# Windowed attention in units of two head pairs, with 64-row score matmuls, normalisation on GpSimd and weight casts on ScalarE

### Which function is being tuned?

```python
scores = np.matmul(q, k.transpose(0, 1, 3, 2)) / np.sqrt(D)      # [2, 8, 768, 768]
keep = (pos[None, :] < 4) | ((rel >= 0) & (rel < 128))            # rel = query - key
a = np.exp(scores - max); a = a / (sum + 1e-9)                    # over kept keys
x = (a @ v), heads side by side                                   # [1536, 512]

h = x @ w_in                                                      # 512 -> 2048
g = (a0 + a1*h + a2*h*h + a3*h*h*h) / (1 + |b0|*|h| + |b1|*h*h + 1e-6)
x = g @ w_out                                                     # 2048 -> 512

expert = argmax(x @ w_gate); gate = softmax(x @ w_gate)[expert]
out = gate * (relu(x @ w1[expert]) @ w2[expert])                  # first 384 rows of each expert
```

### What was edited?

Attention goes in 14 units of two head pairs. The key tile has no zero half: each head's scores are a matmul with 64 contracted rows and 244 columns, and the two heads of a pair write to different PSUM banks. VectorE still takes maximum and reciprocal of the sum, GpSimd multiplies by it in four instructions for each unit, and VectorE instead of ScalarE copies the turned probabilities out of PSUM. The 244 keys are cut in two of 122 for the turn and the value matmuls. ScalarE casts the high part of the weights; the chunks are ordered by the dense step that needs them first, 14 are handled in attention and 18 in dense steps, one each, and each dense step waits for its own chunk. The tail of batch 0's second group moves into the dense steps of batch 1. PSUM banks are dealt out anew, and the zeros written to the output come from a small tile. Without the parts that only rename banks and semaphore counts:

```diff
-KB = KC - P
+KH = KC // 2
 TILES = -(-S // QT)
 STEPS = TILES * PAIRS
+UNITS = STEPS // 2
...
-W_EARLY = 20
+W_EARLY = UNITS
+W_ORDER = sorted(range(2 * FB), key=lambda c: (c - LEAD, 1) if c < FB else (c - FB - 0.5, 0))
+W_POS = {c: i for i, c in enumerate(W_ORDER)}
 SUMS_AT = -(-GT // QT)
+HALF = 256
...
-    kt, _, kt_end = place("kt", [P, 2, PAIRS, 2, KC], fp32, arena)
+    kt, _, at = place("kt", [P, 2, PAIRS, KC], fp32, arena)
+    prob, _, kt_end = place("prob", [P, 2, 4, KC], fp32, at)
     vt, _, at = place("vt", [P, 2, 2, DM], fp32, kt_end)
-    prob, _, at = place("prob", [P, 3, 2, KC], fp32, at)
-    qt, qt_at, at = place("qt", [P, 2, PAIRS, QT], fp32, at)
-    prob_t, _, at = place("prob_t", [P, 2, 4, QT], fp32, at)
-    stage, stage_at, at = place("stage", [P, STAGES, CHUNK], fp32, at)
+    prob_t, _, at = place("prob_t", [P, 4, 4, QT], fp32, at)
...
+    def unit_scores(v):
+        return banks[0:QT, 2 * (v % 2):2 * (v % 2) + 2, :].rearrange("q h (p c) -> q h p c", c=HALF)[:, :, :, 0:KC]
+    def hidden_bank(b, i):
+        return bank[3] if b == 0 and i == 3 else bank[i % 3]
+    TAIL_BANK = (bank[3], bank[7])
+    DOWN_BANK = (bank[4], bank[5], bank[6])
...
         def weight_low(i):
-            dst = slice(i * CHUNK, (i + 1) * CHUNK)
+            c = W_ORDER[i]
+            dst = slice(c * CHUNK, (c + 1) * CHUNK)
             pool.wait_ge(split_hi, i + 1)
             nc.gpsimd.tensor_tensor(w_lo[:, dst], stage[:, i % STAGES, :], w_hi[:, dst], ALU.subtract).then_inc(split_lo, 1)
-        for i in range(W_EARLY):
-            weight_low(i)
         for b in range(B):
+            def normalize(v):
+                pool.wait_ge(inv_ready, b * UNITS + (v + 1))
+                for j in range(4):
+                    last = nc.gpsimd.tensor_scalar(prob[0:QT, v % 2, j], prob[0:QT, v % 2, j], row_inv[0:QT, v % 2, j:j + 1],
+                                                   1.0, ALU.mult, ALU.mult)
+                last.then_inc(p_ready, 1)
+            for v in range(UNITS):
+                normalize(v)
+                if b == 0:
+                    weight_low(v)
...
-            def scores(b, s):
-                t, r = divmod(s, PAIRS)
-                if r == 0:
+            def mask(b, v):
+                t = v // 2
+                if b == 0 and v % 2 == 0:
+                    pe.wait_ge(c_made, MASK_OF[t] + 1)
+                if v >= 2:
+                    pe.wait_ge(exp_ready, b * UNITS + (v - 1))
+                elif b > 0:
+                    pe.wait_ge(num2_ready, b * HSTEPS)
+                    if v == 1:
+                        pe.wait_ge(gates_in, (b - 1) * GROUPS + 1)
+                for h in range(2):
+                    mm(unit_scores(v)[:, h], ident_b[0:QT, 0:QT],
+                       masks[:, MASK_OF[t]:MASK_OF[t] + 1].broadcast_to([QT, 2, KC]), True, False)
+            def scores(b, v):
+                t, w = divmod(v, 2)
+                if w == 0:
                     cnt = (TILES + 1 - t % 2) // 2
-                    pe.wait_ge(kq_in[t % 2], b * (cnt * 48) + (t // 2 + 1) * 48)
+                    pe.wait_ge(kq_in[t % 2], b * (cnt * 32) + (t // 2 + 1) * 32)
                     pe.wait_ge(q_scaled, b * TILES + (t + 1))
-                    if b == 0:
-                        pe.wait_ge(c_made, MASK_OF[t] + 1)
-                if s >= 2:
-                    pe.wait_ge(exp_ready, b * STEPS + (s - 1))
-                elif b > 0:
-                    pe.wait_ge(num2_ready, b * HSTEPS)
-                dst = bank[s % 2][0:QT, 0:2 * KC].rearrange("p (h c) -> p h c", h=2)
-                mm(dst, ident_b[0:QT, 0:QT], masks[:, MASK_OF[t]:MASK_OF[t] + 1].broadcast_to([QT, 2, KC]), True, False)
-                mm(dst, qt[:, t % 2, r], kt[:, t % 2, r], False, True).then_inc(s_ready, 1)
+                for p in range(2):
+                    for h in range(2):
+                        half = slice(h * D, (h + 1) * D)
+                        last = mm(unit_scores(v)[:, h, p], qt[half, t % 2, 2 * w + p], kt[half, t % 2, 2 * w + p],
+                                  False, p == 1)
+                last.then_inc(s_ready, 1)
             def turn(s):
-                pe.wait_ge(p_ready, b * STEPS + (s + 1))
+                v, p = divmod(s, 2)
+                if p == 0:
+                    pe.wait_ge(p_ready, b * UNITS + (v + 1))
                 if s >= 2:
                     pe.wait_ge(pt_ready, b * STEPS + (s - 1))
-                elif b > 0 and s == 1:
+                elif b > 0 and s == 0:
                     pe.wait_ge(x2_ready, b * (GROUPS * GTILES))
                 for h in range(2):
-                    for k, w in enumerate((P, KB)):
+                    for k in range(2):
                         j = 2 * h + k
-                        last = nc.tensor.transpose(bank[2 + s % 2][0:w, j * QT:(j + 1) * QT],
-                                                   prob[0:QT, s % 3, h, k * P:k * P + w], ident[0:QT, 0:QT])
+                        last = nc.tensor.transpose(bank[4 + p][0:KH, j * QT:(j + 1) * QT],
+                                                   prob[0:QT, v % 2, 2 * h + p, k * KH:(k + 1) * KH], ident[0:QT, 0:QT])
                 last.then_inc(pt_psum, 1)
...
-                for k, w in enumerate((P, KB)):
+                for k in range(2):
                     for h in range(2):
-                        last = mm(bank[4 + t % 2][h * D:(h + 1) * D, r * QT:(r + 1) * QT],
-                                  vt[0:w, t % 2, k, (2 * r + h) * D:(2 * r + h + 1) * D],
-                                  prob_t[0:w, s % 2, 2 * h + k], k == 0, k == 1)
+                        last = mm(bank[6 + t % 2][h * D:(h + 1) * D, r * QT:(r + 1) * QT],
+                                  vt[0:KH, t % 2, k, (2 * r + h) * D:(2 * r + h + 1) * D],
+                                  prob_t[0:KH, s % 4, 2 * h + k], k == 0, k == 1)
                 last.then_inc(o_ready, 1)
...
-                    pe.wait_ge(split_lo, W_CHUNKS // 2)
-                    if b > 0:
-                        pe.wait_ge(gates_in, b * GROUPS)
-                if i >= 5:
+                if i < 2:
+                    pe.wait_ge(exp_ready, b * UNITS + (UNITS - 1))
+                if i >= 3 and not (b == 0 and i == 3):
                     pe.wait_ge(num2_ready, b * HSTEPS + (i - 2))
+                if b == 0 and i < FB:
+                    pe.wait_ge(split_lo, W_POS[f] + 1)
                 for k in range(KD):
-                    w = slice(k * FF + f * P, k * FF + (f + 1) * P)
+                    w = slice(f * CHUNK + k * P, f * CHUNK + (k + 1) * P)
                     x = (slice(None), k, slice(g * GT, (g + 1) * GT))
-                    last = three(hidden_bank(i)[:, 0:GT], (w_hi[:, w], w_lo[:, w]), (x_hi[x], x_lo[x]),
+                    last = three(hidden_bank(b, i)[:, 0:GT], (w_hi[:, w], w_lo[:, w]), (x_hi[x], x_lo[x]),
                                  k == 0, k == KD - 1)
                 last.then_inc(h_ready, 1)
...
-                    pe.wait_ge(split_lo, W_CHUNKS // 2 + (i + 1))
+                    pe.wait_ge(split_lo, W_POS[FB + f] + 1)
...
             if b == 0:
+                mask(b, 0)
                 scores(b, 0)
-                scores(b, 1)
-            for s in range(STEPS):
-                if s + 2 < STEPS:
-                    scores(b, s + 2)
-                else:
-                    hidden(s + 2 - STEPS)
-                turn(s)
-                if s >= 1:
-                    values(s - 1)
-                if b > 0 and 0 <= s - TAIL_ATT < TAIL:
-                    tail(b * GROUPS - 1, s - TAIL_ATT)
-            hidden(2)
-            values(STEPS - 1)
-            for i in range(3, LEAD):
-                hidden(i)
+            mask(b, 1)
+            scores(b, 1)
+            for v in range(UNITS + 2):
+                if 1 <= v <= UNITS:
+                    turn(2 * v - 2)
+                    turn(2 * v - 1)
+                if v + 2 < UNITS:
+                    mask(b, v + 2)
+                    scores(b, v + 2)
+                elif b == 0 or v <= UNITS:
+                    hidden(v + 2 - UNITS)
+                if v >= 2:
+                    values(2 * v - 4)
+                    values(2 * v - 3)
+            if b > 0:
+                tail(b * GROUPS - 1, 0)
+                hidden(3)
+            hidden(4)
             for i in range(LAG, HSTEPS + LAG):
                 if LEAD <= i < HSTEPS:
                     hidden(i)
                 elif i == HSTEPS + LAG - 2 and b + 1 < B:
+                    mask(b + 1, 0)
                     scores(b + 1, 0)
-                    scores(b + 1, 1)
                 down(i - LAG)
+                if b > 0 and 0 <= i - TAIL_ODD < TAIL:
+                    tail(b * GROUPS - 1, i - TAIL_ODD)
...
-            def out_of_psum(s):
-                act.wait_ge(pt_psum, b * STEPS + (s + 1))
-                if s >= 2:
-                    act.wait_ge(o_ready, b * STEPS + (s - 1))
```

(150 more changed lines are left out.)

51 lines of the change are left out of this document (26 added, 25 removed).

### Where does the old version spend its time?

One profiled execution on the slowest core, in us unless ns is written; L12 is line 12 of the kernel. 1 busy time (PEld: TensorE's weight loads), 2 busy tenths in 40 slices (PEclk: granted clock), 3 DMA queues, 4 the chain that ended last, 5 costly groups with the idle time before them and its releaser, 6 DMA issues.

```text
span 541.3 us, 7777 instructions
## 1 busy us (share of the span) xinstructions
PE 475.9 (88%) x2604; PEld 358.4 (66%) x2605; DVE 388.0 (72%) x932; ACT 271.2 (50%) x699; POOL 208.0 (38%) x207
## 2 busy tenths in 40 slices
PE   2968989688889899989997996999999999599693
PEld 1434548467678778875554585899988788466371
DVE  3968885999987787898689837777778789512240
ACT  1646664554546656556565745666565665201000
POOL 6323323777765555550000004555555554300100
PEclk9989999899999999999999997999999999979798
DMA  7557752121910104005345240000010000250000
GB/s 166 151 149 228 182 173 61 39 59 44 217 32 0 60 0 109 0 2 170 109 110 134 68 156 1 2 0 1 2 58 2 0 2 0 67 186 21 19 21 20
DMA packets 26904, 38.18 MB, mean 71 GB/s; under 512 B 2840, under 2 KB 15896, under 8 KB 26864
## 3 DMA queue, kind: packets, MB, share of 16 engines
q1 hardware_dynamic: 26384, 36.10, 24.5%
q0 software_dynamic: 480, 1.57, 0.9%
HBM read 30.59 MB, written 7.08 MB: 70 GB/s over the span
## 4 chain that ended last, share of the span: by engine, by line
DVE 38%; PE 38%; POOL 7%; ACT 7%; DMA 6%; issue 3%; SPq 1%; POOLq 0%; DVEq 0%; PEld 0%; ACTq 0%
PE bank L524 33%; DVE h_den L1117 7%; POOL h_den L456 6%; DVE h_den L1114 5%; DVE h_den L1123 3%; ACT h_inv L850 3%; DMA stage<-wh 3%; PE bank L564 3%; ACT h_inv L852 3%; DVE w_hi L1087 3%; DVE neg_max L1095 2%; DVE prob L1074 2%; DVE h_num L1129 2%; DVE h_num L1138 2%; DVE h_num L1136 2%
## 5 line engine op out<-in xcount | busy, mean ns | idle before, releaser
L456 POOL TENSOR_TENSOR h_den<-h_den,h_abs 128x384 f32<-128x384 f32 x64 | 84.1, 1314 | 199.1 <-DVE h_den L1123 199.1
L524 PE MATMUL bank<-w_hi,g_hi 128*128 128x512 f32 x192 | 79.5, 414 | 21.3 <-POOL g_lo L461 19.1
L524 PE MATMUL bank<-x_hi,w_hi 128*128 128x384 f32 x256 | 88.1, 344 | 0.0
L524 PE MATMUL bank<-x_hi,w_lo 128*128 128x384 f32 x256 | 86.3, 337 | 0.0
L524 PE MATMUL bank<-x_lo,w_hi 128*128 128x384 f32 x256 | 86.0, 336 | 0.0
L845 ACT CAST g_hi<-h_num 128x384 fp32r<-128x384 f32 x64 | 32.9, 514 | 93.8 <-DVE h_num L1129 85.2
L524 PE MATMUL bank<-w_hi,g_lo 128*128 128x512 f32 x192 | 77.2, 402 | 0.0
L524 PE MATMUL bank<-w_lo,g_hi 128*128 128x512 f32 x192 | 77.1, 401 | 0.0
L1114 DVE SCALAR_TENSOR_TENSOR h_den<-h_den,coef,h_inv 128x384 f32<-128x384 f32 x64 | 40.0, 624 | 40.0 <-ACT h_inv L852 39.7
L461 POOL TENSOR_TENSOR g_lo<-h_num,g_hi 128x384 fp32r<-128x384 f32 x64 | 64.6, 1009 | 8.0 <-ACT g_hi L845 7.7
L446 POOL TENSOR_TENSOR w_lo<-stage,w_hi 128x512 fp32r<-128x512 f32 x32 | 45.7, 1428 | 54.9 <-DVE w_hi L1087 54.9
(11 more groups left out here) (162 smaller groups left out, 807.3 us busy)
## 6 DMA issues: line engine op xcount, KB each, us to landing
stage<-wh SPq DMA_DIRECT2D x32, 256.0 KB, 3.8
kt<-kh SPq DMA_DIRECT2D x28, 244.0 KB, 5.0
vt<-vh SPq DMA_DIRECT2D x14, 256.0 KB
qt<-qh SPq DMA_DIRECT2D x14, 224.0 KB, 4.1
vt<-vh SPq DMA_DIRECT2D x14, 224.0 KB
result<-kt SPq DMA_DIRECT2D x1, 3072.0 KB, 17.4
x_dram<-x2s SPq DMA_DIRECT2D x12, 256.0 KB, 2.4
w1s<-w SPq DMA_DIRECT2D x1, 2048.0 KB, 8.0
```

The costliest lines, as they stand in the source:

```text
L456: nc.gpsimd.tensor_tensor(h_den[:, i % 2], h_den[:, i % 2], h_abs[:, i % 2], ALU.mult).then_inc(den_ready, 1)
L524: return nc.tensor.matmul(dst, lhsT, rhs, start=start, stop=stop)
```

### What were the times without the change?

| What | Before |
| --- | --- |
| median of 3 runs | 542.06 us (541.23 to 542.75) |
| span of the profiled execution | 541.3 us |
| TensorE matmul busy | 475.9 us (88%) |
| VectorE busy | 388.0 us (72%) |
| ScalarE busy | 271.2 us (50%) |
| GpSimd busy | 208.0 us (38%) |
| chain that ended last | VectorE 38%, TensorE 38%, GpSimd 7%, ScalarE 7%, DMA 6% |

### What happened to the run time?

The edit cost 29.6% of the run time.

The changed kernel takes 701.85 us (median of 4 runs, 701.09 to 702.75) against 541.64 us: ratio 1.2959, 95% interval 1.2903 to 1.3014, 160 us slower. It was forecast at 533 us.

What follows compares the result with a forecast made beforehand. TensorE was taken to pace attention, VectorE and weight transfers to delay batch 0, and a VectorE-GpSimd-ScalarE loop to bound dense steps. Terms -16, -7, +12, +3 and -1 us sum to -9: 533 us, range 520 to 547.

Steps and rivals of the forecast that it cites:

- the loop through GpSimd: Attention: GpSimd's 244-column multiplies, estimated at 0.5 us, hold units at 4.0 us in batch 0, 4.2 to 4.8 in batch 1.
- The compute part of the sum: Attention: -16 us in batch 0, -7 us in batch 1, and -1 us for the start without clearing the key tile.
- The forecast for batch 1: Attention of batch 1: units of 4.2 to 4.8 us, giving -7 us including the tail that leaves.
- the tail that leaves: Attention of batch 1: the tail moved out of it, counted within the -7 us without its own size.
- Score matmuls: Attention on TensorE: overlapping 64-row matmuls remove up to a third of a pair's 1.3 us, 0.4 us a pair.
- the two heads run side by side: Attention on TensorE: two heads' scores overlap if 64-row matmuls do, saving up to 0.4 us a pair.
- Dense steps with weights: Dense steps: the subtraction's collision stays, begins about 0.4 us later and falls in 18 steps instead of 12: +12 us.
- VectorE's cast was not on the dense path: Dense steps: the cast on VectorE was not on the path, the collision of GpSimd's subtraction was.
- The moved tail: Dense loop of batch 1: the tail moved there costs about +3 us.
- The way to the other side: Attention: 64-row matmuls do not overlap, GpSimd holds batch 0's old pace, only dense losses remain: 549 us; slower given 0.22.

### Why was the prediction wrong?

The main cause: the change made the attention's transfers slow and late at once, and every tile then waited for them. The new cut of the 244 keys made the value transfers 122 and 118 rows long, and these kept about 2 of the 16 DMA engines busy (a share of 0.13, 51 GB/s), so that keys and weight chunks behind them landed after 10.2 to 10.6 us. By the program, the longer pipeline of units also frees the value buffer later, and the sync engine, which issues in program order, stood at the wait for it with keys and chunks behind. With the value transfers cut into 128, 112 and 6 rows, and with keys and weight chunks issued ahead of that wait, the changed kernel took 528.0 us instead of 701.85. The row counts alone gave 101 us back (600.9 us), the order alone 105 us (596.3 us); they overlap, since a slow transfer is only waited for where it starts late.

The step that failed is the length of an attention unit (two head pairs) in the changed kernel. The prediction put units at 4.0 us in batch 0 and 4.2 to 4.8 us in batch 1, "held by the loop through GpSimd", for -16 us and -7 us. It summed the engines' instructions and took the transfers as they had been. In the trace of the changed kernel a tile of two units takes 24 us in batch 0, and only 10 of them are compute. But the cut of 244 keys into 122 + 122 rather than 128 + 116 is a change of two transfers, and the longer pipeline of units is a change of when the sync engine comes free. Measured were +77.6 us up to the first dense step and +61.6 us between the dense steps of the two batches. Nothing in the profile before gave a price for rows of 122; it did show that transfers matter here (weight chunks on the chain at 3% of the span), and that keys, values and weights are all issued by the sync engine.

- The row counts by themselves: the kernel before, with 122 + 6 and 106 + 6 rows instead of 128 and 112, took 635.1 us; with 120 + 8 and 105 + 7 it took 541.3 us; with 127 + 1 and 109 + 3 it took 759.7 us. The bad counts are those whose largest divisor up to 16 is small: 2 for 122 and 106, 1 for 127 and 109, but 15 for 120 and 105.
- The order: in the changed kernel the sync engine issued nothing for some 17 to 19 us in each tile that could not be issued in advance, at the values' wait with the next keys behind it (378 to 396 us is one such hole).
- The compute part of the sum was right in direction. With both causes mended the first dense step came 20.8 us earlier than before the change (73.2 against 94.0 us; forecast were -17), and the way to batch 1's first dense step was 16.4 us shorter, of which forecast were -7. A unit took 3.47 us on average in batch 0 against the 4.0 forecast, and 3.49 us in batch 1 against 4.2 to 4.8. The multiply on GpSimd took 0.468 us against the 0.5 forecast.
- What held a unit was not the loop through GpSimd even then: in attention of batch 0 with both causes mended (5 to 73 us), GpSimd's multiply has 8% of the chain, TensorE 40% and key transfers 22%.
- The forecast for batch 1 did not follow from its own rows: 2.08 us for a pair is 4.16 us for two, so units of 4.2 to 4.8 us would have gained nothing, and the -7 us rested on the tail that leaves, for which no row was given.
- Score matmuls: forecast was up to 0.4 us saved for a pair, measured 0.44 (0.98 to 0.54 us). The forecast took a third of 1.3 us, the sum of two overlapping records; the pair itself lasted 0.98 us, so the right size was partly luck. The reason given, that the two heads run side by side, was not borne out: with the heads' order changed so that neighbours share their rows the time was the same, 527.2 us.
- Dense steps with weights: forecast +12 us, measured +15.7. The step was right in kind (5.30 us; forecast were 5.5, measured without the change 5.22), the last chunks were missed: with one chunk handled in each step but two needed, the last ones are ready later than their steps need them, and those four steps take 6 to 10 us. The view that VectorE's cast was not on the dense path held: with the casts back on VectorE such a step takes 5.22 us, with them on ScalarE 5.30 us. In attention the casts on VectorE cost 8 us.
- The moved tail: forecast +3 us in batch 1's dense steps, measured +6.2.
- The way to the other side that was named, GpSimd holding the old pace for 549 us, did not occur: with transfers mended GpSimd kept up, at 3.47 us for a unit against the old 5.22. What did occur was not among the cases.

With both causes mended the time is 13 us under that of the kernel before, against the forecast of -9. (The stretches above are of single profiled executions, whose spans differ by 17.6 us.) That the two numbers are near is partly luck: the larger gains in attention and the larger losses in the dense steps offset each other. The -13 us aren't purely the compute terms either, since the repair issues keys and chunks earlier than the kernel before did, which had three waits for weight chunks of 3.7 to 5.7 us on its chain in batch 0. No run gave that kernel the earlier order, so how much of the gain belongs to the order is open. The error itself is the missing term: 174 us lie between the changed kernel with and without the two repairs.

### What carries over to other kernels?

When a change alters how a tile is cut, read it as a change of every transfer that fills the tile: a first dimension of 122 rows is worth a run with another cut (here 128, 112 and 6 rows, or 120 and 8) before anything else is costed. When it deepens a pipeline, write down for each transfer which wait stands in front of it in its queue: a wait for a late event must not be ahead of a transfer that is needed early, and adding transfers in the middle (20 chunks instead of 14) can bring the fault back. A chain with large DMA pieces and equal busy times is the sign for both.

### What did the hardware show beyond this?

- A slow transfer also holds the engine that issues behind it: the sink rows' issue of 8 KB mostly took 2.5 to 2.8 us in the changed kernel, at most 4.9 us, and 0.3 us in those with value transfers of 128, 112 and 6 rows. With only the order mended it took 2.3 to 6.7 us, so it goes with the row counts.
- After each hole TensorE's clock came back late. Three stretches of batch 1 in the changed kernel (busy time and records of PE, PEld, DVE, ACT, POOL, then granted clock, DMA share, GB/s):

```profile
366.00:370.00 4.00, 3.51 (x25) 2.63 (x26) 3.93 (x9) 1.89 (x8) 1.80 (x4) 0.53 0.00 0
371.00:374.00 3.00, 3.00 (x34) 2.21 (x33) 0.73 (x2) 2.42 (x9) 1.02 (x3) 1.00 0.00 0
...
380.00:388.00 8.00, 0.00 (x0) 0.00 (x0) 0.00 (x0) 0.00 (x0) 0.00 (x0) 0.50 0.19 67
```

In this hole, with TensorE idle, the granted clock is 0.50 (1.2 GHz); it is 0.53 in the first unit after the wait and 1.00 (2.4 GHz) in the second. The chain has 3.52 us for 24 records in the first and 2.37 us for 26 in the second: some 1.2 us of the 22 to 24 us of a tile. The holes are the main loss, the clock a small part on top; with both causes mended, the stretch from 255 to 295 us has 1.00.

- Why a float32 matmul with 64 contracted rows and 244 columns takes about half as long as its share of one with 128 rows, in either order, was not settled.
